# Later gate ranges of an mLSTM attention stage spread over several groups, and the first two groups' loads ahead of them

### Which function is being tuned?

```python
# attention, for every (b, h) and step t; q, k, v: (4, 8, 768, 40)
m_new = np.maximum(f_gate[:, :, t] + m, i_gate[:, :, t])
f_stab = np.exp(f_gate[:, :, t] + m - m_new)
i_stab = np.exp(i_gate[:, :, t] - m_new)
m = m_new
C = f_stab * C + i_stab * np.einsum('bhd,bhe->bhde', vt, kt)
n = f_stab * n + i_stab * kt
y[:, :, t] = sigmoid(o_gate[:, :, t]) * einsum(C, qt) / np.maximum(np.abs(n . qt), 1.0)
# x = y as (3072, 320)
# soft MoE: logits = x @ phi; softmax over tokens (dispatch) and over slots (combine); 8 experts, 4 slots each
# MoE 2:    P = exp(x @ w_gate), 8 Sinkhorn rounds; out += P[:, e] * (relu(x @ w1[e]) @ w2[e])
```

### What does the change do?

SyncE issues the loads of groups 0 and 1 ahead of the gates of later chunks, then group 2, the output gates of chunk 0, and group 3; the output gates of chunks 1 and 2 and the weights of the logits follow inside the loop. On VectorE the second range is scanned behind the second `weigh` and finished in the next group; the third range is done in pieces behind groups 2 to 6. The rounding and the scaled remainders of both ranges go to ScalarE, as do the copies of sums and state of groups 0 to 3. The small masks move to VectorE's start. The transposes of the gate sums and the exponentials are made per range, after group 2 and inside group 6, each with the last columns of its own range. Before the loop there are 9 filler matmuls in place of 6, and in groups 0 to 3 one each in place of 2.

```diff
-        sp.wait_ge(sem("pads_zero"), 1)
-        load_group(0)
+        for i in range(2):
+            sp.wait_ge(sem("pads_zero"), i + 1)
+            load_group(i)
         load_gate(sp, 0, T, S)
+        sp.wait_ge(sem("pads_zero"), SLOTS)
+        load_group(2)
         load_o(0)
-        sp.wait_ge(sem("pads_zero"), SLOTS)
-        for i in range(1, SLOTS):
-            load_group(i)
...
-        load_o(1)
+        load_group(3)
...
+            if i == 0:
+                load_o(1)
+            if i == 2:
+                load_gate_weights()
# GpSimd
-            if i == 1:
+            if i == 2:
                 spread_rows(1)
# ScalarE
+        def copy_first(i):
+            act.wait_ge(sem("sums_ready"), i + 1)
+            if i >= 1:
+                act.wait_ge(sem("num_scaled"), i)
+            act.activation(numden[:, :, :], ps_intra, ACT.Copy).then_inc(sem("sums_read"), 1)
+            act.wait_ge(sem("share_ready"), i + 1)
...
+                last = act.activation(state[i][rows, :, a, :], ps_state[rows, :, :], ACT.Copy)
+            last.then_inc(sem("state_ready"), 1)
+        def split_gates(p):
+            lo, hi = (c * T for c in PHASES[p])
...
+            act.activation(cum_hi[:, lo:hi], gcum[:, lo:hi], ACT.Copy).then_inc(sem("cum_parts"), 1)
+            act.activation(cum_rest[:, lo:hi], gcum[:, lo:hi], ACT.Identity, scale=kind[:, 1:2], bias=sign[:, 3:4]).then_inc(sem("cum_parts"), 1)
+            act.wait_ge(sem("bias_parts"), 3 * p + 1)
+            act.activation(bias_hi[:, lo:hi], gi[:, lo:hi], ACT.Copy).then_inc(sem("bias_parts"), 1)
+            act.activation(bias_rest[:, lo:hi], gi[:, lo:hi], ACT.Identity, scale=kind[:, 3:4], bias=sign[:, 2:3]).then_inc(sem("bias_parts"), 1)
...
+            if i == 2:
+                copy_first(i)
             if i + 2 < NG:
                 exps(i + 2)
-            if i == 0:
+            if i == 1:
+                split_gates(1)
+            if i < B and i != 2:
+                copy_first(i)
+            if i == 1:
                 open_gates(0)
...
             if i == 2:
+                exp_columns(1, bank[5])
+            if i == 3:
                 open_gates(1)
+            if i == 5:
+                split_gates(2)
+            if i == 6:
+                exp_columns(2, bank[0])
# TensorE
+        def turn_columns(phase, dst):
+            lo, hi = PHASES[phase]
+            n = hi - lo
+            pe.wait_ge(sem("gate_c"), phase + 1)
+            for c in range(lo, hi):
+                pe.transpose(dst[:, (c - lo) * P:(c - lo + 1) * P], gcum[:, c * T:(c + 1) * T], ident[:, :])
...
-        keep_busy(pe, 6, bank[7])
+        keep_busy(pe, 9, bank[7])
...
+            if i == 7:
+                pe.wait_ge(sem("ea_ready"), 2)
+                pe.wait_ge(sem("eal_ready"), 2)
-            if i + 2 < NG:
+            if i + 2 < NG and i != 2:
                 spread(i + 2)
...
             if i < B:
-                keep_busy(pe, 2, bank[4])
+                keep_busy(pe, 1, bank[4])
             across(i)
+            if i == 6:
+                pe.wait_ge(sem("exp_ready"), 2 * (i + 3))
+                turn_columns(2, bank[0])
             within(i)
             share(i)
...
             if i == 2:
+                spread(i + 2)
+                turn_columns(1, bank[5])
# VectorE
-        gates_scan(1)
         weigh(0)
-        gates_split(1)
         for i in range(NG):
             if i + 1 < NG:
                 weigh(i + 1)
             if i == 0:
-                gates_scan(2)
+                gates_scan(1)
+                shift_bias(1)
+                last_columns(1)
+            if i == 1:
+                rows_of_sums(1)
+                rows_of_biases(1)
+            if i == 2:
+                scan_max(2)
+                add_before(2)
             if i == 3:
-                gates_split(2)
+                shift_input(2)
+                shift_forget(2)
+            if i == 4:
+                scan_sum(2)
+                shift_bias(2)
+                last_columns(2)
+            if i == 6:
+                rows_of_sums(2)
+                rows_of_biases(2)
```

More of the change, by code:

```diff
@@ L254, in load_group, with load_gate_weights @@
             sp.dma_start(nt[slot][:, :], nat[g, :, :]).then_inc(sem(f"nat_in{slot}"), 16)
-        sp.wait_ge(sem("pads_zero"), 1)
-        load_group(0)
+        for i in range(2):
+            sp.wait_ge(sem("pads_zero"), i + 1)
+            load_group(i)
         load_gate(sp, 0, T, S)
+        sp.wait_ge(sem("pads_zero"), SLOTS)
+        load_group(2)
         load_o(0)
-        sp.wait_ge(sem("pads_zero"), SLOTS)
-        for i in range(1, SLOTS):
-            load_group(i)
[L263 to L266, removed]
-        load_o(1)
+        load_group(3)
+        def load_gate_weights():
+            n = DM // P
+            for dst, src in ((phis, phi), (wgs, w_gate)):
+                sp.dma_start(dst[:, 0:n, :], src[0:n * P, :].rearrange("(c p) s -> p c s", p=P)).then_inc(sem("gate_weights_in"), 16)
+                sp.dma_start(dst[0:DM - n * P, n, :], src[n * P:DM, :]).then_inc(sem("gate_weights_in"), 16)
         for i in range(NG):
@@ L324, in fade_state @@
             pool.wait_ge(sem("state_ready"), i)
-            if i == B:
-                pool.wait_ge(sem("eal_ready"), 1)
+            if i % B == 0 and c in (1, 3):
+                pool.wait_ge(sem("eal_ready"), c // 2 + 1)
             fade = eal[:, c - 1, PAIRS * b:PAIRS * b + PAIRS].unsqueeze(2).unsqueeze(3).to_broadcast([P, PAIRS, 2, D1])
@@ L369, in open_gates @@
             act.activation(o, o, ACT.Sigmoid).then_inc(sem("sig_ready"), 1)
+        def copy_first(i):
[4 more added lines that the diff above has]
+            act.wait_ge(sem("share_ready"), i + 1)
+            if i == 0:
+                act.wait_ge(sem("state_zero"), B)
+            for a in range(2):
+                rows = slice(LOW * a, LOW * a + D)
+                last = act.activation(state[i][rows, :, a, :], ps_state[rows, :, :], ACT.Copy)
+            last.then_inc(sem("state_ready"), 1)
+        def split_gates(p):
+            lo, hi = (c * T for c in PHASES[p])
+            act.wait_ge(sem("kinds"), 3)
+            act.wait_ge(sem("gate_c"), p + 1)
+            act.activation(cum_hi[:, lo:hi], gcum[:, lo:hi], ACT.Copy).then_inc(sem("cum_parts"), 1)
[3 more added lines that the diff above has]
+            act.activation(bias_rest[:, lo:hi], gi[:, lo:hi], ACT.Identity, scale=kind[:, 3:4], bias=sign[:, 2:3]).then_inc(sem("bias_parts"), 1)
         def exps(i):
@@ L392, in copy_logits, with exp_columns @@
             act.activation(logT[:, :], ps_logit, ACT.Copy).then_inc(sem("logT_ready"), 1)
+        def exp_columns(phase, src):
+            lo, hi = PHASES[phase]
+            n = hi - lo
+            act.wait_ge(sem("cols_turned"), phase)
+            act.activation(ea[:, lo:hi, :].rearrange("p c (b h) -> p c b h", h=H),
+                           src[:, 0:n * P].rearrange("p (c b k h) -> p c b k h", b=B, k=KINDS, h=H)[:, :, :, 0, :], ACT.Exp)\
+               .then_inc(sem("ea_ready"), 1)
+            act.activation(eal[:, lo - 1:lo + 1, :], src[:, n * P:n * P + BH].rearrange("p (c h) -> p c h", h=BH // 2), ACT.Exp)\
+               .then_inc(sem("eal_ready"), 1)
         load_gate(act, 1, 0, T)
@@ L400, in attention_act @@
                 copy_xT(i - 3)
+            if i == 2:
+                copy_first(i)
             if i + 2 < NG:
                 exps(i + 2)
-            if i == 0:
-                open_gates(0)
[L405 to L409, removed]
-            if i == 2:
[L411 to L416, removed]
+            if i == 1:
[3 more added lines that the diff above has]
+            if i == 1:
+                open_gates(0)
+            if i == 2:
+                exp_columns(1, bank[5])
+            if i == 3:
                 open_gates(1)
+            if i == 5:
+                split_gates(2)
+            if i == 6:
+                exp_columns(2, bank[0])
             if i == 9:
@@ L526, in share @@
             last.then_inc(sem("share_ready"), 1)
+        def turn_columns(phase, dst):
+            lo, hi = PHASES[phase]
+            n = hi - lo
+            pe.wait_ge(sem("gate_c"), phase + 1)
+            for c in range(lo, hi):
+                pe.transpose(dst[:, (c - lo) * P:(c - lo + 1) * P], gcum[:, c * T:(c + 1) * T], ident[:, :])
+            pe.wait_ge(sem("parity_ready"), 3)
+            pe.wait_ge(sem("lastcum_ready"), phase)
+            pe.matmul(dst[:, n * P:n * P + BH], par_mask[:, :, :].rearrange("p a d -> p (a d)"),
+                      lastcum[:, lo - 1:lo + 1, :].rearrange("p c j -> p (c j)"), start=True, stop=True).then_inc(sem("cols_turned"), 1)
         pe.wait_ge(sem("ones_ready"), 1)
-        keep_busy(pe, 6, bank[7])
+        keep_busy(pe, 9, bank[7])
         pe.wait_ge(sem("ident_ready"), 1)
@@ L545, in attention_pe @@
             if i == B:
-                pe.wait_ge(sem("ea_ready"), 2)
```

(107 more changed lines are left out.)

### Where does the old version spend its time?

One profiled execution on the slowest core, in us unless ns is written; L12 is line 12 of the kernel. 1 busy time (PEld: TensorE's weight loads), 2 busy tenths in 40 slices (PEclk: granted clock), 3 DMA queues, 4 the chain that ended last, 5 costly groups with the idle time before them and its releaser, 6 DMA issues.

```text
span 996.7 us, 19103 instructions
## 1 busy us (share of the span) xinstructions
PE 978.8 (98%) x7253; PEld 919.3 (92%) x7253; DVE 522.9 (52%) x1085; ACT 316.0 (32%) x645; POOL 173.1 (17%) x162
## 2 busy tenths in 40 slices
PE   5999999999999999999999999999999999999998
PEld 3688887579899999999999999999999999999997
DVE  4777775336564544544444444454444444444454
ACT  2335222023233333333333333333333333333332
POOL 3377752133004300030002002100300030000000
PEclk7999999999999999999999999999999999999999
DMA  6687769892000100100020002000200020000111
GB/s 172 193 254 211 198 214 332 311 315 76 1 1 16 59 0 0 54 22 0 0 74 0 0 0 74 0 0 0 74 0 0 0 74 0 0 1 21 40 39 60
DMA packets 23677, 71.95 MB, mean 72 GB/s; under 512 B 3600, under 2 KB 7440, under 8 KB 21584
## 3 DMA queue, kind: packets, MB, share of 16 engines
q1 hardware_dynamic: 23344, 70.94, 22.7%
q10 hardware_dynamic: 288, 0.39, 0.1%
HBM read 63.72 MB, written 3.93 MB: 68 GB/s over the span
## 4 chain that ended last, share of the span: by engine, by line
PE 96%; DVE 2%; DMA 1%; issue 0%; POOL 0%; SPq 0%; ACT 0%; DVEq 0%; POOLq 0%
PE bank L776 23%; PE bank L774 23%; PE bank L775 23%; PE bank L764 9%; PE bank L511 4%; PE bank L459 2%; PE bank L503 2%; PE bank L429 1%; PE bank L446 1%; DMA gate<-in_gates 1%; PE bank L1027 1%; PE bank L474 1%; PE bank L987 1%; PE bank L1006 1%; PE bank L524 1%; PE bank L484 1%
## 5 line engine op out<-in xcount | busy, mean ns | idle before, releaser
L788 DVE SCALAR_TENSOR_TENSOR h_lo<-bank,h_hi 128x384 fp32r<-128x384 f32 x512 | 285.4, 558 | 365.6 <-ACT h_hi L783 365.1
L775 PE MATMUL bank<-w_lo,h_hi 128*128 128x320 f32 x1536 | 475.1, 309 | 0.0
L776 PE MATMUL bank<-w_hi,h_lo 128*128 128x320 f32 x1536 | 474.7, 309 | 0.0
L774 PE MATMUL bank<-w_hi,h_hi 128*128 128x320 f32 x1536 | 474.7, 309 | 0.0
L783 ACT ACTIVATE h_hi<-bank 128x384 fp32r<-128x384 f32 x512 | 251.3, 491 | 511.1 <-PE bank L764 511.1
L774 PEld LDWEIGHTS bank<-w_hi,h_hi 128*128 128x128 f32 x1536 | 289.3, 188 | 0.0
L776 PEld LDWEIGHTS bank<-w_hi,h_lo 128*128 128x128 f32 x1536 | 289.2, 188 | 0.0
L775 PEld LDWEIGHTS bank<-w_lo,h_hi 128*128 128x128 f32 x1536 | 288.8, 188 | 0.0
L764 PE MATMUL bank<-cT,a_buf 128*128 (+1 forms) x512 | 174.4, 341 | 0.0
L764 PEld LDWEIGHTS bank<-cT,a_buf 128*128 128x128 f32 x512 | 96.0, 187 | 4.0 <-issue 3.8
L1316 DVE SCALAR_TENSOR_TENSOR acc<-bank,prob,acc 128x320 f32 (+1 forms) x171 | 92.5, 542 | 2.9 <-PE bank L776 2.9
(11 more groups left out here) (175 smaller groups left out, 481.5 us busy)
## 6 DMA issues: line engine op xcount, KB each, us to landing
s_w<-in_s_w SPq DMA_DIRECT2D x8, 1280.0 KB, 7.9
raw<-in_m_w SPq DMA_DIRECT2D x8, 1280.0 KB, 6.0
nat<-in_nat SPq DMA_DIRECT2D x24, 372.0 KB, 4.7
s_w<-in_s_w SPq DMA_DIRECT2D x16, 512.0 KB, 6.3
m_w<-in_m_w SPq DMA_DIRECT2D x8, 1024.0 KB, 15.2
qk<-in_qk_t SPq DMA_DIRECT2D x48, 160.0 KB
out<-acc SPq DMA_DIRECT2D x8, 480.0 KB, 2.8
s_w<-in_s_w SPq DMA_DIRECT2D x8, 256.0 KB, 6.4
```

The source lines that it names most:

```text
L774: pe.matmul(dst, h_hi[j % HBUF][:, cols], w2_hi[par][:, j, :], start=j == 0, stop=False)
L775: pe.matmul(dst, h_hi[j % HBUF][:, cols], w2_lo[par][:, j, :], start=False, stop=False)
L776: last = pe.matmul(dst, h_lo[j % HBUF][:, cols], w2_hi[par][:, j, :], start=False, stop=j == FJ - 1)
L788: dve.scalar_tensor_tensor(h_lo[j % HBUF][:, :], bank[6 + j % 2][:, 0:TB], 0.0, h_hi[j % HBUF][:, :].bitcast(F32), ALU.max, ALU.subtract). ...
```

### What were the times without the change?

| | before |
|---|---|
| median of 3 runs | 998.69 us (997.31 to 1002.69) |
| profiled execution, its own time / span of its trace | 998.44 us / 996.7 us |
| TensorE matmul busy | 978.8 us (98%) |
| VectorE busy | 522.9 us (52%) |
| ScalarE busy | 316.0 us (32%) |
| GpSimd busy | 173.1 us (17%) |
| chain that ended last | PE 96%, DVE 2%, DMA 1% |
| granted TensorE clock, mean | 0.989 |
| HBM read / written | 63.72 MB / 3.93 MB |

### What happened to the run time?

About level: a run takes 0.3% less time than it did.

The kernel with the change takes 994.72 us (median of 9 runs, 993.92 to 995.09), the kernel before 998.32 us in the same comparison (median of 9, 995.35 to 1002.69). The ratio is 0.997 with an interval of 0.996 to 0.998: faster by about 3.6 us, a third of the 11 us that were forecast. The profiled execution took 994.86 us, its span is 993.2 us.

The account below looks back on a forecast made before the run. From 33.91 us on the chain is TensorE's own work, so only the first 34 us and the groups just behind could gain: 14.5 us, less 3.5 us for load waits, is 11 us, giving 987.5 us, range 980 to 996.

Parts of the forecast that it names:

- the 11 us that were forecast: Whole kernel: 14.5 us gained at group 4's weighted values, less 3.5 us for waits on loads.
- a gain of over 0.5%: Whole kernel: faster by over 0.5%, chance 0.78; within 0.5% had 0.16, slower by over 0.5% had 0.06.
- the direction and the first steps: Start of the attention: kernel faster, group 0 weighed near 15 us, group 1 near 20, later gates landing near 20.
- the landing: Arrival of the later chunks' gates, expected near 20 us, a little later than the 18.89 us before.
- group 4 can be spread near 30 us: After the gates near 20 us: about 8 us of VectorE's steps, then 1.90 us of GpSimd's spreading.
- some 10 us of TensorE's work remain: From group 4's spread to its weighted values on TensorE: some 10 us, so these start near 40 us.
- may cost a little: TensorE's half clock in the early stretches, at 0.65 in the first of them; no size given.
- the 40 us forecast for group 4's weighted values: Group 4's weighted values start near 40 us where they started at 54.52: 14.5 us gained.
- 3.5 us for waits on loads around groups 6 to 10: Groups used 14 us sooner need loads sooner while transfers are nearly full; 3.5 us taken off the gain.
- 3 us for fewer fillers: Early groups on TensorE: about 3 us of the 14.5 us gain comes from fewer filler matmuls.

### Why was the prediction right in direction and three times too large?

The 994.7 us lie inside the range of 980 to 996 us that was given, near its upper end, and not by the sum that led to it; a gain of over 0.5% had a chance of 0.78, and it was 0.3%.

**Main cause of what was measured.** The change gains only with group 1 loaded ahead of the later gates: VectorE can then weigh groups 0 and 1 early and still begin the gate scan at 21.29 us, and TensorE makes the weighted values of group 0 from 18.36 us on where it did from 28.44. With the old order of loads and all else changed the kernel took 1002.2 us, 0.42% slower than before the change (interval 0.25 to 0.59%); with the new order 994.7, 0.3% faster. The other parts of the change (VectorE's order, the copies on ScalarE, the nine fillers ahead of the loop) were not taken out singly. It gains only 3.6 us because what follows was held by ScalarE and GpSimd and then ran at half clock. The rows of the second gate range were ready at 28.18 us, but GpSimd, which works in the order of its program, placed them at 32.49, behind an output that waited for ScalarE's table load and sigmoid. TensorE idled and then worked at 0.50 of its clock, from 34.5 to 44.5 us. With GpSimd's order altered and the sigmoids of chunks 0 to 2 replaced by copies (no table loads there, and the sigmoids' values left out), the kernel took 988.8 us, 0.88% faster than before (interval 0.62 to 1.14%): 8.6 of the 11 us that had been forecast.

**Right: the direction and the first steps.** Groups 0 and 1 were expected to be weighed near 15 and 20 us; they were weighed at 13.79 and 16.97. The later gates were expected near 20 us; the scan behind them began at 21.29. VectorE's work from the landing to the finished rows was taken as 8 us; it was 6.9, so the rows were ready at 28.2 us, as forecast.

**Wrong step: "group 4 can be spread near 30 us".** This was the landing, VectorE's sum and 1.90 us of GpSimd's own work. It left out what stood ahead of that in GpSimd's program, which the diff shows: the placing moves from GpSimd's step of group 1 to that of group 2, behind the opening of group 0's output. The opening of group 0 waits for the sigmoid, and the sigmoid now stands on ScalarE behind the copies of group 1, at 28.89 us behind a table load of 1.28. GpSimd began 4.3 us after the rows were ready, and group 4 was spread at 34.80. Letting GpSimd place the rows first brought group 4's weighted values from 48.94 to 45.37 us and the time to 992.4 us.

**Wrong step: "some 10 us of TensorE's work remain".** It took 14.1 us, as most of it ran at 1.2 GHz. The half clock was foreseen as something that "may cost a little"; it cost 4.4 us in this one stretch, since with fillers in the idle time the same work took 9.7 us at full clock. The 10 us fit the work at full clock and left out the clock. The two steps, 4.8 and 4.1 us, make up the whole difference between the 40 us forecast for group 4's weighted values and the 48.94 measured.

**Wrong step: 3.5 us for waits on loads around groups 6 to 10.** That the size fits is luck; the cause did not hold. From group 4 to the last group 3.3 us were lost (5.4 us ahead at the one, 2.1 at the other), and TensorE waited for no load between 28 and 160 us, although the transfers were up to 1.05 busy at 26 to 60 us. Nearly all of the loss was the second sigmoid: a table load at 46.51, 2.34 us of sigmoid, the load of the exponential's table back at 50.72, TensorE waiting at 52.66 and then the half clock up to about 58 us. With copies in place of the sigmoids that wait and that half clock were gone, and group 5's weighted values started at 52.12 in place of 56.46 us. From group 4 to the last group it then took 107.4 us, against 110.2 after the change, 110.2 also with GpSimd's order altered alone or with the idle time filled alone, and 106.9 before: 2.8 of the 3.3 us. Before the change the same sigmoid and table loads ran from 45.38 to 50.73 us and TensorE did not wait for them; that its two fillers in each of these groups gave the time for it was not tried.

**Unsettled: 3 us for fewer fillers.** With the old number put back (two in place of one in each of groups 0 to 3) the kernel took 996.8 us, but its runs fall into two bunches, near 994 us with a mean clock of 0.992 to 0.994 and near 999.5 with 0.985 to 0.990; the interval of its ratio, 0.9969 to 1.0013, covers both no gain and 3 us. Nor is it known what the nine fillers ahead of the loop are worth. With six, TensorE waited 3.15 us ahead of its first spread (to 11.41 us) and made group 0's scores at half clock in 2.08 us; with nine it did not wait, and they took 1.16 us at full clock.

Of the measured 3.5 us between the two profiled spans, only 2.1 stand at the end of the attention stage. About 1.5 come from a stretch of half clock near 214 us that the profiled execution before had and the one after had not; it also came and went among the other runs, so it is not put down to the change.

Two rules of the Trainium skill bear on this. Its page "ScalarE: Activation LUTs", section "Table sets: the hidden batching unit", says that the exponential and the sigmoid sit in different table sets, that a copy is in every set, and that calls should be batched by set. The trace agrees: each sigmoid here has a load of 1283 ns ahead of it and another before the next exponential, the copies between need none, and with copies for the sigmoids of chunks 0 to 2 their loads are gone. The section "What ACT_TABLE_LOAD costs" of the same page gives a switch about 1.38 us of drain besides. This trace shows none: the copies end at 46.49 us, the load runs from 46.51, and the sigmoid starts at 47.80.

### What carries over to other kernels?

When work is moved to come earlier, follow it through the program order of every engine that it passes, and ask what each of them is waiting for at that moment: a small step on GpSimd or ScalarE that was hidden behind a long wait becomes the wait. Price an idle time of TensorE not by its length alone but also by the work behind it, which may run at half clock; here 2.7 us of idle cost 4.4 us more. Before filling an idle time, measure the filler, and take it out again once the idle time is gone.

### What did the hardware show that was not expected?

- The half clock is a cost that moves. Before the change it fell at 11 to 28 us, ahead of TensorE's part of the chain; after it fell at 17 to 20, 35 to 44 and 55 to 58 us and hit the chain. The length of the wait ahead does not settle it: behind 0.8 us of waiting at 52 us the changed kernel fell to half clock, behind 1.1 us at 48 us the one with GpSimd's order altered and copies for sigmoids did not. The changed kernel with two fillers in each of groups 0 to 3 took 993.3 us in one run and 1001.6 in another, with mean clocks of 0.994 and 0.985.
- Nearly full transfers did not mean a wait. At 26 to 36 us the DMA engines were 0.94 to 1.05 busy, and the longest wait for a load was 0.71 us, for group 3's scores at 27.50. The one load that did matter was the early one: group 1's scores waited 6.68 us when their load stood behind the gates and the output gates.
- Small VectorE instructions stretched several times over: the 128x8 step of a normalization took 0.17 us as a rule and 1.86 at 32.86 us in the kernel after, while GpSimd ran its 128x1024 multiplication, which itself took 2.21 us there and 1.90 in other runs. The two end together, there (34.72 and 34.70) and in other runs: with the idle time filled, a 128x8 step of 1.82 us ends at 35.04 and GpSimd's at 35.01. The reciprocal, a 128x8 step too, took 0.20 us in all 24 groups of the changed kernel. That the one instruction holds the other is likely by this; it was not tried.
